# Second network: normalised rows turned in 32x32 blocks by VectorE and moved through DRAM, not turned by TensorE

### Which function is being tuned?

```python
def _moe_ref(x, w_in, w_out):              # first network, 3072 x 384 -> 2048 -> 384
    h = np.maximum(x @ w_in, 0.0)
    return h * h @ w_out

def _moe2_ref(x, w_in, w_out, g_ln):       # second network, 3072 x 384 -> 1024 -> 384
    h = x @ w_in
    e = np.exp(h - np.max(h, axis=-1, keepdims=True))
    solu = h * (e / (np.sum(e, axis=-1, keepdims=True) + 1e-09))
    mu = np.mean(solu, axis=-1, keepdims=True)
    var = np.mean((solu - mu) ** 2, axis=-1, keepdims=True)
    ln = (solu - mu) / np.sqrt(var + 1e-06) * g_ln
    return ln @ w_out

x = attention(r, k, v, w, u)               # a linear recurrence, 4 x 8 heads x 768 x 48
return _moe2_ref(_moe_ref(x, ...), ...)
```

### What was edited?

For the first 22 tiles the normalisation's output is written in 32-column quarters, VectorE turns it in 32x32 blocks (128 x 1024 elements in one instruction), and SyncE stores the 512 KB in DRAM and loads them back in four DMAs that put the blocks in place. ScalarE makes the high part from the loaded rows, GpSimd the low part (`lo`, 128 x 1024), which VectorE made before. The first product runs three tiles ahead of the second instead of two. Tiles 22 and 23 are still turned by TensorE. The order of ScalarE's, VectorE's and GpSimd's work in a step changes with it. Cut to its core:

```diff
@@ -172,6 +175,17 @@
 
         raw2 = rkT[:].rearrange("p a b n -> p a (b n)")
         soft = [attn[:].rearrange("p h c -> p (h c)"), xT_flat[:, 0:F2]]
+        ln_rows = [decay[:].rearrange("p a q n -> p (a q n)"), relus[:].rearrange("p a n -> p (a n)")]
+        lnT_raw = [x[:].rearrange("p k n -> p (k n)")[:, 0:F2].bitcast(F32) for x in (xT_hi, xT_lo)]
+
+        def by_quarter(x):
+
+            return x.rearrange("p (b f n) -> p f b n", b=BLOCKS, f=FT2)
+
+        def by_feature(x):
+
+            return x.rearrange("p (f b n) -> p f b n", b=BLOCKS, f=FT2)
+
         lnT_hi = [g_hi[:].rearrange("p a n -> p (a n)"), win_hi[:, KT * F2:(KT + 1) * F2]]
         lnT_lo = [g_lo[:].rearrange("p a n -> p (a n)"), win_lo[:, KT * F2:(KT + 1) * F2]]
 
@@ -202,6 +216,7 @@
         def chunk_weights(j):
             return w_chunk[0:KR].unsqueeze(2).to_broadcast([KR, PAIRS, D])
 
+        ln_turned = nc.dram_tensor("ln_turned", (NT, P, BLOCKS, FT2 * BLOCK), F32, kind="Internal").ap()
         x_heads = nc.dram_tensor("x_heads", (NT, 2, SUBS, D, C), F32, kind="Internal").ap()
 
         LN_BANK, OUT_BANKS, H2_BANKS = 2, [4, 7], [5, 0]
...
@@ -361,9 +378,28 @@
             def store(t, par):
                 sp.wait_ge(out_copied, t + 1)
                 sp.dma_start(out[bass.ds(t, 1)].rearrange("a p n -> (a p) n"), rkv[:, par, 0]).then_inc(stored[par], 16)
-            with sp.Fori(0, NT // 2) as i:
-                for par in range(2):
-                    store(i * 2 + par, par)
+            def turn(t, par):
+                sp.wait_ge(turned, t + 1)
+                sp.dma_start(ln_turned[bass.ds(t, 1)].rearrange("a p b n -> (a p) b n"),
+                             raw2[:, par].rearrange("p (b n) -> p b n", b=BLOCKS)).then_inc(turned_stored, 16)
+                if isinstance(t, int) and t < 2:
+                    sp.wait_ge(h_done, NB * FT1)
+                else:
+                    sp.wait_ge(lnT_lo_done, t - 1)
+                sp.sem_inc(lnT_raw_free, 1)
+                sp.wait_ge(turned_stored, (t + 1) * 16)
+                quarters = ln_turned[bass.ds(t, 1)].rearrange("o (a j) b n -> (o b) j a n", j=BLOCK)
+                for b in range(BLOCKS):
+                    sp.dma_start(lnT_raw[par][b * BLOCK:(b + 1) * BLOCK].rearrange("j (a n) -> j a n", a=BLOCKS),
+                                 quarters[b]).then_inc(lnT_loaded[par], 16)
+
+            def step(t, par):
+                if in_range(t, 0, TURNED - 1):
+                    turn(t, par)
+                if in_range(t, 2, NT + 1):
+                    store(t - 2, par)
+
+            steps(sp, step)
             for par in range(2):
                 sp.wait_ge(stored[par], 16 * NT // 2)
 
@@ -462,6 +498,13 @@
                     pool.wait_ge(h2_done, t - 1)
                 nc.gpsimd.tensor_tensor(xs[:, 1, par], cols(x2T, t), f32(xs[:, 0, par]), ALU.subtract).then_inc(xs_lo_done, 1)
 
+            def lo(t, par):
+                pool.wait_ge(lnT_hi_done, t + 1)
+                if not (isinstance(t, int) and t < 2):
+                    pool.wait_ge(out_done, t - 1)
+                nc.gpsimd.tensor_tensor(by_feature(lnT_lo[par]), by_quarter(lnT_raw[par]), by_feature(f32(lnT_hi[par])),
+                                        ALU.subtract).then_inc(lnT_lo_done, 1)
+
             def power(t, par):
                 pool.wait_ge(var_ready, t + 1)
                 nc.gpsimd.tensor_tensor(rstd[:, par:par + 1], var2[:, par, 1:2], minus_half[:], ALU.pow).then_inc(
@@ -472,6 +515,8 @@
                     power(t, par)
                 if in_range(t + 2, 0, NT - 1):
                     xs_lo(t + 2, par)
+                if in_range(t, 1, TURNED):
+                    lo(t - 1, 1 - par)
 
             xs_lo(0, 0)
             xs_lo(1, 1)
...
@@ -577,6 +622,7 @@
                         w2_hi(f - W2_SLOT)
                     if not attention and f == FT1 - 2:
                         exponent(0, 0)
+                        xs_hi(2, 0)
                 if attention:
                     xT_split(g + 1)
                 if weights:
@@ -593,31 +639,49 @@
 
             def exponent(t, par):
                 act.wait_ge(max_done, t + 1)
-                if not (isinstance(t, int) and t < 2):
-                    act.wait_ge(lnT_done, t - 1)
                 nc.scalar.activation(soft[par], h2(par), ACT.Exp, bias=neg_max[:, par:par + 1],
                                      accum_out=esum[:, par:par + 1]).then_inc(exp_done, 1)
 
+            def hi(t, par):
+                if in_range(t, 0, TURNED - 1):
+                    act.wait_ge(lnT_loaded[par], (t // 2 + 1) * 64 if isinstance(t, int) else (t - par) * 32 + 64)
+                    source, to = by_quarter(lnT_raw[par]), by_feature(lnT_hi[par])
+                else:
+                    act.wait_ge(lnT_done, t - TURNED + 1)
+                    source, to = lnT_psum, lnT_hi[par]
+                if not (isinstance(t, int) and t < 2):
+                    act.wait_ge(out_done, t - 1)
+                nc.scalar.activation(to, source, ACT.Copy).then_inc(lnT_hi_done, 1)
+
+            def copy_out(t, par):
+                act.wait_ge(out_done, t + 1)
+                if not (isinstance(t, int) and t < 2):
+
+                    act.wait_ge(stored[par], 16 * (t // 2) if isinstance(t, int) else (t - par) * 8)
+                nc.scalar.activation(rkv[:, par, 0], ps[:, OUT_BANKS[par], 0:DM], ACT.Copy).then_inc(out_copied, 1)
+
             def step(t, par):
-                if in_range(t, 1, NT):
-                    act.wait_ge(lnT_done, t)
-                    if not (isinstance(t, int) and t < 3):
-                        act.wait_ge(out_done, t - 2)
-                    nc.scalar.activation(lnT_hi[1 - par], lnT_psum, ACT.Copy).then_inc(lnT_hi_done, 1)
-                if in_range(t + 2, 0, NT - 1):
-                    xs_hi(t + 2, par)
-                if in_range(t, 2, NT + 1):
-                    act.wait_ge(out_done, t - 1)
-                    if not (isinstance(t, int) and t < 4):
-
-                        act.wait_ge(stored[par], 16 * (t // 2 - 1) if isinstance(t, int) else (t - par - 2) * 8)
-                    nc.scalar.activation(rkv[:, par, 0], ps[:, OUT_BANKS[par], 0:DM], ACT.Copy).then_inc(out_copied, 1)
+                if isinstance(t, int) and t == NT - 1:
+                    hi(t - 1, 1 - par)
                 if in_range(t, 0, NT - 1):
                     act.wait_ge(ln_params, t + 1)
-                    nc.scalar.activation(soft[par], soft[par], ACT.Identity, bias=ln_bias[:, par:par + 1],
+                    rows, to = soft[par], soft[par]
+                    if in_range(t, 0, TURNED - 1):
+                        if not (isinstance(t, int) and t < 2):
+                            act.wait_ge(turned, t - 1)
+                        rows, to = by_feature(rows), by_quarter(ln_rows[par])
+                    nc.scalar.activation(to, rows, ACT.Identity, bias=ln_bias[:, par:par + 1],
                                          scale=ln_scale[:, par:par + 1]).then_inc(ln_done, 1)
                 if in_range(t + 1, 0, NT - 1):
                     exponent(t + 1, 1 - par)
+                if in_range(t, 1, NT - 2):
+                    hi(t - 1, 1 - par)
+                if in_range(t + 3, 0, NT - 1):
+                    xs_hi(t + 3, 1 - par)
+                if in_range(t, 2, NT + 1):
+                    copy_out(t - 2, par)
+                if isinstance(t, int) and t == NT - 1:
+                    hi(NT - 1, par)
 
             block_of(0, True, True)
             with act.Fori(1, NB - 2) as g:
@@ -808,9 +872,6 @@
                     dve.wait_ge(dve_small, base + 4)
                     nc.vector.tensor_scalar(var2[:, par, 1:2], var2[:, par, 0:1], EPS_VAR, None, ALU.add).then_inc(
                         var_ready, 1)
-                if in_range(t, 1, NT):
-                    dve.wait_ge(lnT_hi_done, t)
-                    nc.vector.tensor_tensor(lnT_lo[1 - par], lnT_psum, f32(lnT_hi[1 - par]), ALU.subtract).then_inc(lnT_lo_done, 1)
                 if in_range(t, 0, NT - 1):
                     dve.wait_ge(rstd_ready, t + 1)
                     if not (isinstance(t, int) and t < 2):
@@ -821,7 +882,19 @@
                                                    in1=ln_scale[:, one], op0=ALU.mult, op1=ALU.mult).then_inc(ln_params, 1)
                 if in_range(t + 1, 0, NT - 1):
                     maximum(t + 1, 1 - par)
+                if in_range(t, 0, TURNED - 1):
+                    dve.wait_ge(ln_done, t + 1)
+                    if not (isinstance(t, int) and t < 2):
+                        dve.wait_ge(turned_stored, (t - 1) * 16)
+                    nc.vector.transpose(raw2[:, par], ln_rows[par]).then_inc(turned, 1)
+                if in_range(t + 1, 0, NT - 1):
                     times_h(t + 1, 1 - par)
+                if isinstance(t, int) and t == NT - 1:
+                    for n in range(TURNED, NT):
+                        dve.wait_ge(lnT_lo_done, n)
```

(49 more changed lines are left out.)

### Where does the old version spend its time?

The page is one execution under the profiler, slowest core; times in us unless marked ns, Lnnn a source line. Parts: engine busy times, 40 slices in busy tenths (PEclk is TensorE's granted clock), DMA queues, the critical chain, the costliest instruction groups (busy, mean ns, idle before and its releaser), DMA issues.

```text
span 714.4 us, 12892 instructions
## 1 busy us (share of the span) xinstructions
PE 704.1 (99%) x4806; PEld 597.5 (84%) x4806; DVE 427.2 (60%) x698; ACT 278.6 (39%) x442; POOL 177.9 (25%) x157
## 2 busy tenths in 40 slices
PE   8989999999999999999999999999999999999997
PEld 6778888888888888888888888887999999999997
DVE  6587776455535644465544443476866666667763
ACT  3444444223332324232423342354444444444443
POOL 8743442143303440332222010000111111111110
PEclk9999999999999999999999999999999999999999
DMA  8725552233203430224123020130000000000000
GB/s 201 218 80 148 163 126 74 58 94 83 78 0 102 117 89 0 77 77 105 49 67 89 23 82 1 29 89 1 11 23 23 22 22 22 22 22 22 22 23 33
DMA packets 46385, 46.29 MB, mean 65 GB/s; under 512 B 4112, under 2 KB 41104, under 8 KB 46352
## 3 DMA queue, kind: packets, MB, share of 16 engines
q1 hardware_dynamic: 44480, 40.91, 21.1%
q10 hardware_dynamic: 1872, 4.92, 2.5%
HBM read 37.16 MB, written 8.65 MB: 64 GB/s over the span
## 4 chain that ended last, share of the span: by engine, by line
PE 93%; DVE 3%; ACT 1%; SPq 1%; DMA 1%; POOL 1%; issue 0%; POOLq 0%
PE ps L879 17%; PE ps L881 16%; PE ps L880 16%; PE ps L1021 13%; PE ps L1067 9%; PE ps L1071 5%; PE ps L1054 3%; PE ps L956 3%; PE ps L896 2%; PE ps L961 2%; PE ps L874 1%; PE ps L871 1%; PE ps L870 1%; PE ps L921 1%; DMA x2T<-rk 1%; PE ps L886 1%
## 5 line engine op out<-in xcount | busy, mean ns | idle before, releaser
L750 DVE SCALAR_TENSOR_TENSOR ps<-ps,relu 128x512 f32<-128x512 f32 x96 | 67.1, 699 | 173.8 <-ACT relu L551 173.8
L551 ACT ACTIVATE relu<-ps 128x512 f32<-128x512 f32 x96 | 57.4, 598 | 259.6 <-PE ps L881 253.1
L879 PE MATMUL ps<-xT_hi,win_hi 128*128 128x512 f32 x270 | 105.1, 389 | 1.0 <-DVE attn L696 1.0
L880 PE MATMUL ps<-xT_lo,win_hi 128*128 128x512 f32 x270 | 105.0, 389 | 0.0
L881 PE MATMUL ps<-xT_hi,win_lo 128*128 128x512 f32 x270 | 105.0, 389 | 0.0
L879 PE MATMUL ps<-g_hi,wout_hi 128*128 128x512 f32 x252 | 100.5, 399 | 0.0
L881 PE MATMUL ps<-g_hi,wout_lo 128*128 128x512 f32 x252 | 98.2, 390 | 0.0
L880 PE MATMUL ps<-g_lo,wout_hi 128*128 128x512 f32 x252 | 98.1, 389 | 0.0
L1021 PE MATMUL ps<-win_hi,xs 128*128 128x512 f32 x288 | 83.0, 396 | 0.0
L433 POOL TENSOR_TENSOR rkT<-rkT,decay 112x1024 f32<-112x1024 f32 x20 | 54.9, 2747 | 95.0 <-DMA rkT<-rk 95.0
L467 POOL TENSOR_TENSOR rstd<-var,minus_half 128x1 f32<-128x1 f32 x24 | 13.2, 551 | 238.3 <-DVE var L809 238.3
(11 more groups left out here) (154 smaller groups left out, 1174.6 us busy)
## 6 DMA issues: line engine op xcount, KB each, us to landing
rkT<-rk SPq DMA_DIRECT2D x44, 192.0 KB, 3.4
rkv<-tok SPq DMA_DIRECT2D x20, 288.0 KB, 3.9
rkv<-tok SPq DMA_DIRECT2D x40, 144.0 KB, 3.7
out<-rkv SPq DMA_DIRECT2D x24, 192.0 KB, 1.9
x_heads<-y_heads SPq DMA_DIRECT2D x40, 96.0 KB, 2.9
xT<-x_heads SPq DMA_DIRECT2D x20, 192.0 KB, 2.5
x2T<-w_in ACTq DMA_DIRECT2D x6, 384.0 KB, 3.3
x2T<-w_out ACTq DMA_DIRECT2D x6, 384.0 KB, 3.3
```

The costliest lines, as they stand in the source:

```text
L551: nc.scalar.activation(relu[:], ps[:, HB0 + f % 2], ACT.Relu).then_inc(relu_done, 1)
L750: nc.vector.scalar_tensor_tensor(out=square, in0=square, scalar=0.0, in1=relu[:], op0=ALU.max, op1=ALU.mult).then_inc(square_done, 1)
L879: nc.tensor.matmul(out_ap, w_hi, x_hi, start=first, stop=False)
L880: nc.tensor.matmul(out_ap, w_hi, x_lo, start=False, stop=False)
```

### What were the times without the change?

| | |
|---|---|
| time, median (lowest to highest) | 716.16 us (716.13 to 717.88) |
| profiled execution: its own time, span | 716.41 us, 714.4 us |
| TensorE busy | 704.1 us, 99% of the span, granted clock 1.00 |
| VectorE, ScalarE, GpSimd busy | 427.2, 278.6, 177.9 us |
| chain that ended last: TensorE's share | 93% |
| stretch 600 to 700 us, all of it second network | TensorE 100.00, VectorE 67.98, ScalarE 47.33, GpSimd 16.21 us busy |
| one of VectorE, mean: L785 maximum, L790 times h, L793 row statistics (two a tile), L813 low part | 1225, 1224, 685, 1225 ns |
| one of ScalarE, mean: L598 exponential, L617 normalise, L606 high part | 1118, 1243, 1027 ns |
| one of GpSimd, mean: L467 power, L463 low part of the input | 551, 1018 ns |
| DMA in the second network: mean rate | 22 GB/s |

### What was predicted before the run?

The prediction took TensorE to bound the second network, with the other engines' rounds limiting after the change at likeliest 8.6 us a tile. Its sum was 716.2 - 17.4 + 5 + 3.5, about 708 us, range 699 to 722.

### Did it help?

New time over old: 0.9765, so faster.

The changed kernel takes 699.63 us (median of four runs, 699.34 to 699.78); the kernel before took 716.35 us beside it. The ratio is 0.9765, 95% interval 0.9753 to 0.9777: 16.7 us less. The prediction had the direction and about half the size.

The account below looks back on a forecast made before the run.

Parts of the forecast that it names:

- TensorE bounds the second network, and the transposes lie on its path: Second network: TensorE is always busy; its transposes hold the queue 0.79 us of a 9.17 us tile, 17.4 us over 22 tiles.
- The other engines' rounds become the limit: Per tile, second network: VectorE about 8.2 us, GpSimd's round about 8.4, so 8.4 to 8.9 a tile, giving back 5 us.
- The forecast's own terms: VectorE: 0.9, 0.6, scale, 1.2, 1.2, 1.2, 1.3 us; GpSimd's round: power, normalise 1.2, exponential 1.3, high 1.0, low 2.75.
- The way through DRAM takes 8 to 9 us and the lead just covers it: Round trip of 512 KB per tile, sized from 3.3 us for 384 KB one way; two tiles of lead just cover it.
- The start costs about 3.5 us more idle TensorE, once: Second network's start: third first product waits behind the second power, first second product for the round trip; 3.5 us together.
- The other wait in the forecast: Second network's start: the first second product waits for the DRAM round trip; part of the 3.5 us more idle TensorE.
- The way to the other side: VectorE's small operations and power wait for GpSimd's low part; round about 9.3 us, kernel about 722 us; slower had chance 0.25.

### Why was the prediction right in direction and wrong in size?

The main cause of the measured 16.7 us is that TensorE no longer turns 22 tiles of normalised rows. It bounded the second network before and bounds it after: a tile went from 9.17 to 8.30 us, with no idle time in front of the matmuls. Two runs show it from both sides. Eight transposes per step, whose output nobody reads, put back into the changed kernel for 21 tiles made it 717.94 us, 18.3 more, at 9.17 us a tile. The kernel before, with seven of the eight transposes left out for 22 tiles and nothing else changed, took 700.05 us.

Point by point:

- *TensorE bounds the second network, and the transposes lie on its path.* Right. The forecast took 0.79 us a tile for them, 17.4 us in all. Taking them out measured 0.87 a tile, about 19 us: the first product behind them also became 0.07 us shorter (4.12 instead of 4.19).
- *The other engines' rounds become the limit: VectorE about 8.2 us, the round through GpSimd's low part about 8.4, likeliest 8.6 with the handoffs, and that gives back 5 us.* This is the step that failed. Nothing was given back. While those engines were catching up, their round was 7.83 to 7.98 us in the trace, 0.3 to 0.5 under TensorE's 8.30. The forecast's own terms, with the scale (VectorE's 128x1 product behind GpSimd's power) at 1.0 us, add up to 7.4 us for VectorE and to about 7.9 for the round through GpSimd, although the low part in it was sized at 2.75 us by a multiply in the attention stage and measured 2.40. What lifted these to 8.2 and 8.4, and then to 8.6, was allowance for which no row was given, when the margin in question was a few tenths. How near the limit was is shown by a run in which VectorE took a tile's row statistics twice: the round became 8.96 us, TensorE waited 0.42 us in front of a first product, and the kernel took 716.12 us, with almost the whole gain gone.
- *The way through DRAM takes 8 to 9 us and the lead just covers it.* Too long, but harmless. The store landed after 2.7 us, each load after 2.6 to 2.8, and the first tile's way took 7.4 us in the run where something waited for it. In the steady stretch ScalarE's high part never waited for it.
- *The start costs about 3.5 us more idle TensorE, once.* Right in kind. GpSimd makes the low part of tile 3's input behind the second tile's power (the -1/2 power of the variance), so TensorE stood for 3.7 us in front of that first product (the fourth, where the forecast said the third), and then the granted clock was 0.53 for 3.6 us, which cost 1.7 more; the forecast had no slow clock in it. Against 1.2 us of idle time there before, that is 4.2 us more. The other wait in the forecast, of the first second product for the round trip, was hidden behind this one. With that one operation moved ahead of the power it came out, at 2.6 us, and the kernel took 697.75 us.
- *The way to the other side: VectorE's small operations wait for the end of GpSimd's low part.* Seen, but only on an operation with two tensor inputs: the variance scaling took 0.41 instead of 0.22 us, ending when the low part ended, and the single-input addition to the softmax's sum (128x1) in the same stretch kept its 0.15. The row statistics kept their length as well. So the power behind them came about 0.2 us later, not a whole microsecond.

The sum, with measured terms: 22 x 0.87 = 19.1 us out of the tiles, less 4.2 at the start, plus the 1.1 us that TensorE waited for ScalarE before the last second product in the kernel before, which is gone. That is 16.0 us of the 16.7; the rest was not traced. The two waits of the kernel before, at the start and at the end:

```profile
497.81 1.09 PE L1054 MATMUL ps<-ident,attn 128*128 128x128 f32 x8 [1.01 <-ACT attn L617]
...
706.94 0.44 PE L1067 MATMUL ps<-wout_hi,win_hi 128*128 128x384 f32 x1 [1.11 <-ACT win_hi L606]
```

The forecast's sum, 716.2 - 17.4 + 5 + 3.5, makes 707.3 and was rounded up to 708. Against the measured terms it lacks 1.7 us of the transposes and the 1.1 at the end, has 0.7 too little at the start, and has the 5 us that did not come. The range held the measured 699.63 only at its lower end, 699.

The Trainium skill, "SBUF — State Buffer", section "Who interferes with whom", says that a VectorE instruction with two SBUF inputs contends with a GpSimd instruction that reads SBUF, by an exclusive lock on ports that the two engines share, and that VectorE with at most one SBUF input, outside its two-port modes, does not contend. This trace agrees: the scale, with two inputs, took 0.96 us to the end of GpSimd's operation, and the single-input addition to the softmax's sum took 0.15 us inside GpSimd's 2.40. In the run with the early input GpSimd had nothing to do behind the second power, and the scale there took 0.16 us.

The Trainium skill, "TensorE: Matmul & The Clock Gate", section "What's actually happening", says that the engine's clock is halved after it has been idle and comes back under load. The trace agrees at the start, where a mean of 0.53 was granted behind 3.7 us without work and 1.00 behind that; in the run with the early input TensorE stood for 2.6 us and kept 1.00.

### What carries over to other kernels?

When one engine is busy for the whole of a stage, work moved off it is worth its full queue time for as long as the other engines' round stays under the new one, as it did here; so work out that round from rows, without an allowance, and say how wide the margin is. Where nothing yet shows the round, look for a stretch in which the other engines are catching up: their spacing there is their own speed. The longer pipeline was paid for once at its start, in idle time and, behind that, in a lower clock, 4.2 us here, and the first thing to look at there is the order of the small work that feeds the bounding engine.

### What did the runs show of the hardware?

- VectorE's turn of 128 x 1024 fp32 elements in 32x32 blocks took 1.25 us, about as long as its maximum and multiply of that size (1.23 each in the same tile), and GpSimd's subtraction of that size took 2.40 us in each of the 22 tiles (2.391 to 2.410).
- 149 GB/s of DMA traffic beside the matmuls (560 to 680 us) did not lengthen them: a second product took 4.18 us (609.66 to 613.84), and 4.19 in the kernel before (521.21 to 525.40), with 21 GB/s in the same stretch.
- A 128x1 VectorE operation with two tensor inputs took 0.96 us when it met a GpSimd operation, against 0.15 to 0.16 alone, and it lay on the chain of every tile.
